# Padding value loads to multiples of 16 rows, and moving query sums and the band mask of batch 0 onto TensorE

### What does this kernel compute?

```python
# q, k, v: (batch 4, heads 8, seq 576, head_dim 64)
q_d, k_d, v_d = (t.reshape(B, H, S // 4, 4, D).mean(axis=3) for t in (q, k, v))
out_up = np.repeat(sm_attn(q_d, k_d, v_d), 4, axis=2)       # coarse attention, 144 groups
mask = np.abs(pos[:, None] - pos[None, :]) < 4              # band attention, 7 keys per query
scores = np.where(mask, scale * q @ k.T, -1e9)
attn = softmax(scores)
x = out_up + attn @ v                                       # -> (2304 tokens, 512)

h = x @ w_in;  r = np.maximum(h, 0);  g = s * (r * r) + b   # first expert, d_ff 2048
x = g @ w_out
h = x @ w_in2; g = h - np.tanh(h)                           # second expert, d_ff 2048
out = g @ w_out2
```

### Which lines change?

The host pads the band values of batch 0 from 38 to 48 rows and the coarse values of all batches from 72 to 80 rows, and the loads carry these rows too. In batch 0 the queries of the first two thirds are no longer summed in groups of four by VectorE: the score of a step is accumulated over the four members of a group in four matmuls for each head, 8 in place of 2, into the banks of the hidden tile. Two of the four key sums go to GpSimd. The band mask is added by TensorE, by a matmul of the identity with a mask that GpSimd has spread out, in place of two VectorE operations per half; the scaling by 1/8 moves into the exponential. The scaling of the first four steps' probabilities moves from ScalarE to VectorE. The dense values wait until the score banks are free. The scheduler's assumed costs are changed with it.

```diff
+BROWS, VROWS = 48, 80
+KEYS_POOL = (2, 3)
...
-    o.add("SP", 1.0, (0, 1, 2), ("load_band0",), kbytes=700)
+    o.add("SP", 1.0, (0, 1, 2), ("load_band0",), kbytes=885)
...
-        o.add("DVE", 0.8, (0, 0, hp), ("key_groups", hp), [("load_k0", hp)])
-        o.add("DVE", 1.15, (0, 0, hp), ("query_groups", hp, 0), [("load_q0", hp)])
+        o.add(*(("POOL", 1.5, (0, 2, hp)) if hp in KEYS_POOL else ("DVE", 0.68, (0, 0, hp))), ("key_groups", hp), [("load_k0", hp)])
...
-        o.add("PE", 1.3, (0, 0, 6), ("dense_values", a), [("dense_place", a), ("load_band0",)])
+        o.add("PE", 1.3, (0, 0, 40), ("dense_values", a), [("dense_place", a), ("load_band0",), ("score_exp", 0, NPAIR - 1)])
...
+    def scores_at(b, i):
+        if b == 0 and i < NPAIR:
+            return hid[:, i % 2, :], s_rawfull, s_rawfree, i + 1
+        r, m = bank("scores", b, i)
+        return pa[:, r, :], s_full[r], s_free[r], m
...
-                    sp.dma_start(stage_of(b, n), vc[b - 1, (n - 8) // 2, n % 2, :, :]).then_inc(s_stage[slot], 16)
+                    sp.dma_start(own[0:VROWS, slot, 0:2 * GROUP * HD], vc[b - 1, (n - 8) // 2, n % 2, :, :]).then_inc(s_stage[slot], 16)
...
-                sp.dma_start(val0[0:HG, half, :, :, :, :].rearrange("p k t h d -> p (k t h d)"), values0[half, :, :]
+                sp.dma_start(val0[0:VROWS, half, :, :, :, :].rearrange("p k t h d -> p (k t h d)"), values0[half, :, :]
...
-                    sp.dma_start((band0, band1)[u][e * HD:e * HD + BK, 0:EVEN[e], :, :].rearrange("p c h d -> p (c h d)"),
+                    sp.dma_start((band0, band1)[u][e * HD:e * HD + BROWS, 0:EVEN[e], :, :].rearrange("p c h d -> p (c h d)"),
...
+                g.tensor_copy(dmask0[:, 1:BLOCKS, :], over(dmask[:, 1, :], [[0, BLOCKS - 1], [1, BK]])).then_inc(s_dmask, 1)
+                g.tensor_copy(dmask0[:, 0, :], dmask[:, 0, :]).then_inc(s_dmask, 1)
...
+            elif kind == "key_groups":   # GpSimd
+                keys = kT0[:, hp, HALO:HALO + SEQ].rearrange("p (g t) -> p t g", t=GROUP)
+                g.tensor_tensor(out=pc[:, 2:2 + 2 * THIRDS:THIRDS, :], in0=keys[:, 0:2, :], in1=keys[:, 2:4, :], op=ALU.add
+                                ).then_inc(s_kpair, 1)
+                g.wait_ge(s_kpair, n + 1)
+                g.tensor_tensor(out=plain[:, hp, :], in0=pc[:, 2, :], in1=pc[:, 2 + THIRDS, :], op=ALU.add).then_inc(s_kg[hp], 1)
...
             elif kind == "dense_max":
-                ve.scalar_tensor_tensor(out=pr[:, 0, :], in0=src[:, 0, :], scalar=HD ** -0.5, in1=dmask[:, 0, :],
-                                        op0=ALU.mult, op1=ALU.add).then_inc(s_dmax, 1)
-                ve.scalar_tensor_tensor(out=pr[:, 1:BLOCKS, :], in0=src[:, 1:BLOCKS, :], scalar=HD ** -0.5,
-                                        in1=over(dmask[:, 1, :], [[0, BLOCKS - 1], [1, BK]]), op0=ALU.mult, op1=ALU.add
-                                        ).then_inc(s_dmax, 1)
-                ve.tensor_reduce(mx, pr, AX_X, ALU.max).then_inc(s_dmax, 1)
-                ve.tensor_tensor(pr, pr, over(mx, [[1, BLOCKS], [0, BK]]), ALU.subtract).then_inc(s_dmax, 1)
+                ve.tensor_reduce(mx, src, AX_X, ALU.max).then_inc(s_dmax, 1)
+                ve.tensor_tensor(pr, src, over(mx, [[1, BLOCKS], [0, BK]]), ALU.subtract).then_inc(s_dmax, 1)
...
+            elif kind == "score_scale":  # VectorE
+                ve.tensor_tensor(pc[0:rows, ones, :], pc[0:rows, ones, :], over(cinv[0:rows, ones], [[1, ones.stop - ones.start], [0, GROUPS]]),
+                                 ALU.mult).then_inc(s_pc, ones.stop - ones.start)
...
             elif kind == "dense_scores":
+                if a == 0:
+                    pe.wait_ge(s_dmask, 13)
+                pe.matmul(acc[:, a, 0:BLOCKS * BK], ident[:, :], dmask0[:, :, :].rearrange("p c n -> p (c n)"), start=True, stop=False)
...
             elif kind == "dense_values":
+                    pe.wait_ge(s_rawfree, NPAIR)
...
             elif kind == "scores":
+                for h2 in range(2 if raw else 0):
+                    rows = slice(h2 * HD, (h2 + 1) * HD)
+                    if h2:
+                        one.then_inc(s_rawhalf, 1)
+                        pe.wait_ge(s_rawhalf, i + 1)
+                    for t in range(GROUP):
+                        one = pe.matmul(hid[0:2 * TQ, i % 2, h2 * GROUPS:(h2 + 1) * GROUPS],
+                                        qT0[rows, hp, 0:NOW_Q].rearrange("p (n t) -> p n t", t=GROUP)[:, :, t], plain[rows, hp, :],
+                                        start=t == 0, stop=t == GROUP - 1)
```

More of the change, by code:

```diff
@@ L267, in run @@
                 seen = self.seen.get(step[0], 0.0) if step[0] != "load_stage" or step[1] == 0 else 0.0
-                dma_free = max(dma_free, start + 1.4) + kbytes / (300.0 if step[0] != "load_stage" or step[1] < 2 else 230.0)
+                dma_free = max(dma_free, start + 1.4) + kbytes / (380.0 if step[0] in SEEN and step[:2] != ("load_stage", 2) and step[:2] != ("load_stage", 3) else 300.0)
                 end = dma_free + 0.6 + seen
@@ L323, in plan @@
     for half in range(2):
-        o.add("SP", 0.5, (0, 1, half), ("load_values0", half), kbytes=590)
-    o.add("SP", 1.0, (0, 1, 2), ("load_band0",), kbytes=700)
+        o.add("SP", 0.5, (0, 1, half), ("load_values0", half), kbytes=655)
+    o.add("SP", 1.0, (0, 1, 2), ("load_band0",), kbytes=885)
     o.add("SP", 0.5, (2, 3), ("load_q1",), kbytes=393)
-    o.add("SP", 1.0, (2, 4), ("load_band1",), kbytes=700)
-    o.add("POOL", 5.0, (0, 1), ("dense_mask",))
+    o.add("SP", 1.0, (2, 4), ("load_band1",), kbytes=885)
@@ L364, in plan @@
     o.add("POOL", 1.5, (0,), ("identity",))
-    o.add("POOL", 5.5, (1, 0, 14), ("masks",))
+    o.add("POOL", 5.5, (1, 0, 14), ("masks",), [("key_groups", hp) for hp in KEYS_POOL])
     o.add("ACT", 2.4, (0, 9), ("constants",), [("identity",)])
@@ L388, in plan @@
             else:
[L389 to L393, removed]
+                after = [("key_groups", hp)] + ([("query_groups", hp), ("hidden1", 0, 0)] if behind else [("load_q0", hp)]) + used
+            raw = b == 0 and not behind
+            o.add("PE", 1.15 if raw else 0.15 * n, (0, b, rank), ("scores", b, i), after + ([("score_exp", b, i - 2)] if raw and i > 1 else []), lead(b, behind), fills=not raw)
+            o.add("DVE", 0.62 if b == 0 else 0.95, (0, b, i), ("score_max", b, i), [("scores", b, i)], .8 if b else 0.5)
             after = [("score_max", b, i)] + used + ([("score_inverse", *earlier)] if earlier else [])
-            o.add("ACT", 0.25 + 0.6 * n, (0 if b else -1, b, rank), ("score_exp", b, i), after,
-                  empties=("scores", b, i))
+            o.add("ACT", 0.2 + 0.42 * n, (0 if b else -1, b, rank), ("score_exp", b, i), after,
+                  empties=None if raw else ("scores", b, i))
             o.add("DVE", 0.2, (0, b, i), ("score_inverse", b, i), [("score_exp", b, i)], .8 if b else 0.6)
-            o.add("ACT", 0.36 * n, (0 if b else -1, b, rank + 1), ("score_scale", b, i), [("score_inverse", b, i)])
+            o.add(*(("DVE", 0.5, (0, b, i)) if raw else ("ACT", 0.33 * n, (0 if b else -1, b, rank + 1))), ("score_scale", b, i), [("score_inverse", b, i)])
             for kh in range(turned_in(b)):
@@ L707, in build @@
     dpT = behind("dpT", [P, FOURS, PAIRED, P], *room_h)
-    pT0 = behind("pT0", [P, 2, 2, NOW, 2, TQ], *room_h)
+    pT0 = behind("pT0", [P, 2, 2, NOW * 2 * TQ], *room_h)
+    dmask0 = behind("dmask0", [P, BLOCKS, BK], *room_h)
     val0 = behind("val0", [P, 2, 2, GROUP, HEADS // 2, HD], *room_l)
@@ L793, in build @@
     s_q1, s_val0, s_band = sem("s_q1"), [sem(f"s_val0{i}") for i in range(2)], [sem(f"s_band{i}") for i in range(2)]
-    s_kg, s_qg = sem("s_kg"), sem("s_qg")
+    s_kg, s_kpair, s_qg = [sem(f"s_kg{hp}") for hp in range(NPAIR)], sem("s_kpair"), sem("s_qg")
+    s_rawhalf, s_rawfull, s_rawfree = sem("s_rawhalf"), sem("s_rawfull"), sem("s_rawfree")
     s_ql, s_kl, s_vl = sem("s_ql"), sem("s_kl"), sem("s_vl")
@@ L1127, in gpsimd_program @@
                 g.wait_ge(s_dmask, n)
+                g.tensor_copy(dmask0[:, 1:BLOCKS, :], over(dmask[:, 1, :], [[0, BLOCKS - 1], [1, BK]])).then_inc(s_dmask, 1)
+                g.tensor_copy(dmask0[:, 0, :], dmask[:, 0, :]).then_inc(s_dmask, 1)
+            elif kind == "key_groups":
+                hp, = key
+                n = KEYS_POOL.index(hp)
+                g.wait_ge(s_k0[hp], 16)
+                if n:
+                    g.wait_ge(s_kg[KEYS_POOL[n - 1]], 1)
+                keys = kT0[:, hp, HALO:HALO + SEQ].rearrange("p (g t) -> p t g", t=GROUP)
[3 more added lines that the diff above has]
+                g.tensor_tensor(out=plain[:, hp, :], in0=pc[:, 2, :], in1=pc[:, 2 + THIRDS, :], op=ALU.add).then_inc(s_kg[hp], 1)
             elif kind == "masks":
@@ L1262, in vector_program @@
                 ve.tensor_reduce(plain[:, hp, :], kT0[:, hp, HALO:HALO + SEQ].rearrange("p (g t) -> p g t", t=GROUP), AX_X, ALU.add
```

(55 more changed lines are left out.)

33 lines of the change are left out of this document (13 added, 20 removed).

### What does the profiler show before the change?

One profiled execution on the slowest core, in us unless ns is written; L12 is line 12 of the kernel. 1 busy time (PEld: TensorE's weight loads), 2 busy tenths in 40 slices (PEclk: granted clock), 3 DMA queues, 4 the chain that ended last, 5 costly groups with the idle time before them and its releaser, 6 DMA issues.

```text
span 909.1 us, 16361 instructions
## 1 busy us (share of the span) xinstructions
PE 873.1 (96%) x6253; PEld 823.7 (91%) x6253; DVE 584.1 (64%) x792; ACT 439.6 (48%) x1056; POOL 370.5 (41%) x367
## 2 busy tenths in 40 slices
PE   7599899989999999999999999999999999999998
PEld 7499798988899999999999999899899998989897
DVE  7163699879889899988120476786844437644443
ACT  3366764662466445544564644544543426433332
POOL 3168698989755344453562200011411135212110
PEclk9689899999999999999999999999999999999999
DMA  7643514351131121200212151010420101301012
GB/s 219 184 156 115 164 46 156 103 180 48 57 129 45 70 71 70 70 2 24 74 36 70 62 183 52 24 38 33 137 73 24 47 24 48 93 24 47 24 48 69
DMA packets 31606, 71.29 MB, mean 78 GB/s; under 512 B 3392, under 2 KB 12608, under 8 KB 31232
## 3 DMA queue, kind: packets, MB, share of 16 engines
q1 hardware_dynamic: 30584, 69.32, 23.7%
q10 hardware_dynamic: 944, 0.92, 0.3%
HBM read 60.79 MB, written 9.44 MB: 77 GB/s over the span
## 4 chain that ended last, share of the span: by engine, by line
PE 78%; POOL 10%; DMA 6%; DVE 2%; issue 2%; ACT 1%; SPq 1%; POOLq 0%; ACTq 0%
PE hid L2095 18%; PE acc L2058 17%; PE hid L2030 17%; PE acc L2112 14%; PE pa L2112 7%; POOL own L1154 4%; DMA wa_raw<-in_w1a_dram 3%; POOL gl L1192 2%; PE pa L1990 2%; POOL apart L1167 2%; DMA own<-in_qc_dram 1%; DMA own<-in_vc_dram 1%; DVE x2l L1546 1%; POOL vd L1160 1%; PE acc L1879 1%
## 5 line engine op out<-in xcount | busy, mean ns | idle before, releaser
L1192 POOL TENSOR_TENSOR gl<-relu,gh 128x288 fp32r<-128x288 f32 x128 | 129.9, 1016 | 154.1 <-PE acc L2058 111.0
L2058 PE MATMUL acc<-gl,wbh 128*128 128x288 f32 (+1 forms) x512 | 152.0, 297 | 6.4 <-POOL gl L1192 6.4
L2030 PE MATMUL hid<-xh,wah 128*128 128x288 f32 x512 | 153.9, 302 | 0.6 <-DVE wal L1370 0.5
L2058 PE MATMUL acc<-gh,wbh 128*128 128x288 f32 (+1 forms) x512 | 153.3, 299 | 0.0
L2058 PE MATMUL acc<-gh,wbl 128*128 128x288 f32 (+1 forms) x512 | 151.2, 295 | 0.0
L2030 PE MATMUL hid<-xh,wal 128*128 128x288 f32 x512 | 151.0, 296 | 0.0
L2030 PE MATMUL hid<-xl,wah 128*128 128x288 f32 x484 | 142.3, 295 | 0.0
L1761 ACT ACTIVATE relu<-hid 128x288 f32<-128x288 f32 x128 | 52.5, 410 | 155.0 <-PE hid L2030 97.9
L2095 PE MATMUL hid<-x2h,wqh 128*128 128x384 f32 x336 | 113.2, 337 | 2.4 <-DVE odd L1582 2.4
L2095 PE MATMUL hid<-x2h,wql 128*128 128x384 f32 x336 | 113.2, 337 | 0.0
L2095 PE MATMUL hid<-x2l,wqh 128*128 128x384 f32 x336 | 112.8, 336 | 0.0
(11 more groups left out here) (185 smaller groups left out, 1811.7 us busy)
## 6 DMA issues: line engine op xcount, KB each, us to landing
w2b_raw<-in_w2b_dram SPq DMA_DIRECT2D x24, 512.0 KB, 3.2
kl<-in_kw_dram SPq DMA_DIRECT2D x6, 960.0 KB, 7.1
vl<-in_vw_dram SPq DMA_DIRECT2D x6, 960.0 KB, 5.3
x2T<-ystage SPq DMA_DIRECT2D x8, 576.0 KB, 3.5
x2raw<-x2T SPq DMA_DIRECT2D x10, 384.0 KB, 4.0
out_dram<-ostage SPq DMA_DIRECT2D x30, 128.0 KB, 2.4
own<-in_kc_dram SPq DMA_DIRECT2D x12, 288.0 KB
own<-in_qc_dram SPq DMA_DIRECT2D x12, 288.0 KB
```

The costliest lines, as they stand in the source:

```text
L1192: g.tensor_tensor(out=gl[:, turn % LRING1, 0:NS], in0=relu[:, f % 2, :], in1=gh[:, turn % GRING1, 0:NS].bitcast(F32), op=ALU.subtract).the ...
L2030: one = pe.matmul(dst, w[:, f, d, :], x[:, j % XRING, d, :], start=i == 0, stop=i == 3 * KT - 1)
L2058: one = pe.matmul(acc[:, d, n], w[:, f, cols], g[:, turn % ring, n], start=(f == 0 and p == 0), stop=(f == FT - 1 and p == 2))
```

### How long did it take before?

| | us |
|---|---|
| median of 3 runs (lowest, highest) | 912.48 (908.83, 913.45) |
| the profiled execution's own time | 910.93 |
| its span in the profile | 909.1 |
| TensorE matmuls busy (share) | 873.1 (96%) |
| VectorE busy (share) | 584.1 (64%) |
| ScalarE busy (share) | 439.6 (48%) |
| GpSimd busy (share) | 370.5 (41%) |

### What happened to the run time?

Slower: a run takes 1.2% more time than it did.

The changed kernel takes 922.19 us (median of 4 runs, 921.22 to 923.09) where the kernel before takes 912.3 us: a ratio of 1.0115, 95% interval 1.0086 to 1.0144. The change makes the kernel slower by 9.9 us.

What follows compares the result with a forecast made beforehand. The first 53 us were taken to bound the gain, with batch 0's attention stalled by late expert weights. 11.8 + 3 + 1 = 15.8 us, less 1 us given back: 912.5 - 14.8 = 897.7; predicted 897.5 us, between 890 and 905.

Steps and rivals of the forecast that it cites:

- The assumption that a gain in the head reaches the end undiminished: From the first-layer matmuls at 53.34 us on, TensorE waits little (largest 6.4 and 2.9 us), so earlier gains reach the end.
- Uneven transfers hold the first weights, and padding removes 11.8 us: In batch 0's attention, 38- and 72-row loads on few engines delay expert weights; 48 and 80 rows remove ScalarE's 11.82 us wait.
- A clock that stays high is worth another 3 us: Without the idle stretch, two groups of 32 matmuls take 1.54 us instead of 2.83, and some transposes gain: 3 us.
- The raw scores, mask and key sums together bring 1 us: At the chain's front, VectorE's relief against eight score matmuls for two and GpSimd's added key sums and mask copies: 1 us gained.
- the strongest way to the other side: Scores and dense values cost 3 us a step over four, key sums 2 us, stall stays: about 917 us; slower 0.03.

### Why was the prediction wrong?

The change costs 9.9 us (912.3 to 922.19 us) where 14.8 us of gain were forecast. The main cause of the loss is none of its operations but the order that the kernel's own scheduler draws up once its constants are changed. With all operations and the head of the change (the first 53 us, up to the first hidden matmul), and only the order behind the first hidden tile as before, the kernel took 909.68 us; that order costs 12.5 us. With only the scheduler's old load rates and score costs put back the changed kernel took 908.84 us.

Two things had to go wrong to miss by 24.7 us. In the profiled executions the head came out 1.3 us shorter where 15.8 us were counted on (11.8 for the wait for weights, 3 for the clock, 1 for the moved work), and 12.6 us were lost behind it where 1 us was. The second turned a small gain into a loss; the first would by itself have kept the gain far below the forecast.

**The assumption that a gain in the head reaches the end undiminished** is the step that failed and turned the sign. It rested on the kernel before, in which TensorE waits little after 53 us. That is a property of that order. The padded loads alone did keep it: with the order fixed, the squarings of the first expert ran 8.3 us earlier at the first and 9.4 us earlier at number 44, counted from 0. But the diff also changed the assumed rate of loads from 300 to 380 KB per us and the assumed costs of score steps, and the scheduler moved GpSimd's sums of batch 1 ahead of the low parts of weights. The prediction does not mention these constants, which gives them 0 us. The new load rates and landing times put into the kernel before, with nothing else, cost 4.9 us; in the changed kernel the old rates give back 10.9 us (8.1 when each is set against the kernel before that was run beside it). The old step costs alone give back too little to be clear of the noise. It is not one wait: with the GpSimd step that waits 10 us for its load moved back, 2.2 us came back and the rest was lost at other places. Which displaced steps make up the rest, no run separates; it is all lost between 84 and 250 us.

**Uneven transfers hold the first weights, and padding removes 11.8 us**: right in mechanism, too large in size. With padding alone the weights came 9.7 us earlier and the kernel took 904.45 us, 6.5 us less than before. In the kernel before, a median of two DMA packets is in flight from 25.0 to 28.9 us, at 66 GB/s and a DMA share of 0.28 from 25 to 30 us; with padding alone there are 16 or more, and the share is near 1. The Trainium skill, "DMA: Bandwidth & Descriptors", section "Why a DMA increments its semaphore by 16 and not by 1", says that a copy uses the largest number of engines up to 16 that divides its row counts; by that, as an estimate, 38 rows would fall on 2 engines, 72 on 12, and 48 and 80 on 16. The trace agrees for the 38 rows, with its two packets in flight before and 16 or more after.

**A clock that stays high is worth another 3 us**: not seen in the changed kernel, and in part with padding alone. Two of the four groups of 32 matmuls of the weighted sum took 2.83 us before, at a granted clock of 0.50. With padding alone one of them is back at 1.54 us and the last still takes 2.83 us; in the changed kernel three of the four run slow. TensorE now stops elsewhere. With padding alone it stops for 5.20 us at 30.6 us, in the middle of the weighted sum of band values, at a DMA share of 0.99, where the kernel before stopped for 1.60 us. With the loads held back, at a share of 0.02, that stop was gone. That is 3.6 of the lost us; the 1.60 us stood in the timeline of before, named only "issue", and nothing there told that the stop would grow. The Trainium skill, "Runtime: NRT & Kernel Launch", section "Instruction fetch mechanics", has each engine fetch its code in 16 KB blocks through its own DMA queue at a cost that is "mostly hidden". Packets of 16 KB are in the trace, and one ends 1.2 to 1.7 us ahead of the restart in each of 23 such stops; if the stop is that fetch, its cost is not hidden here: 5.2 and 6.1 us at full DMA load.

**The raw scores, mask and key sums together bring 1 us**: wrong in sign for the raw scores, the score products that take the queries unsummed. Eight matmuls over 64 rows take 3.44 us where two over 128 took 0.65 us, 2.8 us a step, at full clock, and a step at half clock took 4.55 us. Next to the padding, with every engine in the order of before, they cost 8.0 us (912.86 against 904.91 us). Mask, key sums and scaling cost or bring less than 1 us. The size is not fixed either: in the order that the scheduler draws up for the same operations with its old load rates, the first squaring started 7.3 us earlier than in the kernel before, raw scores and all. The prediction had named 3 us a step as part of the strongest way to the other side, and set it off in the sum against VectorE's relief without a size for either. That way's own terms were also added wrongly: four steps of 3 us and 2 us for the key sums, with the stall left in place, make 926.5 us and not 917; the measured 922.19 us lies between, by another way.

**The terms do not add.** Padding alone brings 6.5 us, the raw scores alone about 1.4 us, and both with the rest cost 1.9 us (912.86 against 910.91 us) in the old order. Without the padding the longer scores lie in the time in which the weights are late anyway, and ScalarE waits 0.24 us for them in place of 11.82; with it they are on the path. In the changed kernel the padding is worth only 1 to 2 us (923.3 us without it).

So the account, from the medians: -6.5 us for the padding, +0.5 for mask, key sums and scaling, +8.0 for the raw scores beside them, -3.2 between the two orders of the head (912.86 with all in the old order, 909.68 with the new head) and +12.5 for the order behind it make +11.3 us, against 9.9 measured; the medians of the kernel before, from which the terms are taken, themselves differ by 1.4 us (910.91 and 912.3). The -3.2 us are the weakest term: in the profiles of these two kernels the first squaring starts at the same time (57.19 and 57.21 us).

### What carries over to other kernels?

Where a program schedules itself, a changed cost constant is a change to the whole kernel: compare the orders before counting a gain, or fix the order and change one thing. A stall that one change removes may be the cover of another change in the same diff, so price each with the other in place. Pad loads whose row counts leave most DMA engines idle, as 38 rows did here, but expect the loads that then run at full rate to meet something else, here most likely the fetch of TensorE's own code.

### What did the runs show of the hardware that was not expected?

- TensorE can stop in the middle of a row of matmuls for 5.2 to 6.1 us ("issue") while the DMA share is near 1, and ran the same matmuls without a stop at a share of 0.02. A 16 KB packet of the instruction queue ends 1.2 to 1.7 us ahead of the restart in all 23 stops over 0.5 us in the first 60 us of the sixteen profiled kernels. At one place, at DMA shares of 0.95 to 1.00, the stop ranged from 0.98 to 5.30 us.
- With loads of 38 and 72 rows queued ahead of the expert weights, a median of two DMA packets was in flight from 25.0 to 28.9 us; with 48 and 80 rows in their place it was 16 or more.
- Sixteen matmul records of 64x144 against 64*96 weights took 3.44 us at a granted clock of 1.00 (215 ns each), against 0.65 us for four of 128x144 (163 ns each): half the rows brought nothing. The slower ones also take every fourth query as weights; no run separates the two.
- Two kernels with the same operations, the same loads and the same order of the head differed by 12.5 us through the order of the work and of the loads behind it (909.68 and 922.19 us).
